# Splitting the emptying of transpose banks between ScalarE and DVE by row half instead of by head

### What is the reference?

```python
def _attn_ref(q, k, v):                    # (4, 8, 1152, 64) each
    q_pool = q.reshape(B, H, S // 2, 2, D).mean(axis=3)
    scores = scale * np.matmul(q_pool, k.transpose(0, 1, 3, 2))
    attn = np.exp(scores - np.max(scores, axis=-1, keepdims=True))
    attn = attn / (np.sum(attn, axis=-1, keepdims=True) + 1e-09)
    return np.matmul(attn, v)

x = attn_out.transpose(0, 2, 1, 3).reshape(B * 576, H * D)
h = x @ w_in;  x = (h * np.cos(h)) @ w_out            # layer 1
h = x @ w_in2; x = np.where(h > 0, h, np.exp(np.minimum(h, 0)) - 1) @ w_out2
```

### Which lines change?

ScalarE emptied both banks of head 1 and DVE both banks of head 0. Now, for both heads, DVE empties the bank of row half 0 and ScalarE that of row half 1. DVE's copy for head 1 is placed after its score drains, in the order of the ring. The waits of the weighted sum name the entries that are emptied last by either engine.

```diff
             def by_act(e):
 
-                return e[0] in ("rest", "k", "q") or e[0] == "big" and e[2] == 1
+                return e[0] in ("rest", "k", "q") or e[0] == "big" and e[3] == 1
...
-                        wait_taken(pe, last_turned(n))
-                        wait_taken(pe, ("big", n, 0, 1))
+                        if half == 0:
+                            wait_taken(pe, ("big", n, 1, 0))
+                            wait_taken(pe, ("big", n, 1, 1))
+                        else:
+                            wait_taken(pe, ("big", n, 0, 0))
+                            wait_taken(pe, ("rest", n))
...
                 def slot(p, i):
                     n = p * SLOTS + i
                     for e in entries(p, i):
-                        if e[0] == "big" and not by_act(e):
+                        if e[0] == "big" and not by_act(e) and e[2] == 0:
                             turned_copy(e)
...
                     for e in entries(p, i):
                         if e[0] == "o":
                             summed(e)
+                        elif e[0] == "big" and not by_act(e) and e[2] == 1:
+                            turned_copy(e)
```

### Where does the old version spend its time?

How to read it: one execution, slowest core, us unless ns; L and a number is a source line. 1 busy time by engine, 2 the same in 40 slices (tenths; PEclk the granted TensorE clock), 3 DMA queues, 4 the chain that set the end, 5 groups by cost and what they waited for, 6 DMA issues and landing times.

```text
span 1324.6 us, 25696 instructions
## 1 busy us (share of the span) xinstructions
PE 1258.6 (95%) x9808; PEld 1103.4 (83%) x9808; DVE 836.2 (63%) x1600; ACT 639.7 (48%) x1201; POOL 516.5 (39%) x581
## 2 busy tenths in 40 slices
PE   4999999999999978999999999998999999999998
PEld 3777777777777758899999999997999999999997
DVE  2777777777777758976767676797343434343432
ACT  3676666766676635543434343556232323232322
POOL 5676667766667537611111111475111111111110
PEclk9899999999999999999999999999999999999999
DMA  3322222322222113300000000232000000000000
GB/s 92 83 61 73 55 56 55 78 69 73 56 55 55 51 30 114 96 1 1 0 0 0 0 0 0 65 107 69 1 10 16 8 16 6 18 1 23 0 24 25
DMA packets 85915, 51.07 MB, mean 39 GB/s; under 512 B 40512, under 2 KB 75328, under 8 KB 85824
## 3 DMA queue, kind: packets, MB, share of 16 engines
q1 hardware_dynamic: 85824, 49.82, 14.0%
HBM read 45.09 MB, written 4.72 MB: 38 GB/s over the span
## 4 chain that ended last, share of the span: by engine, by line
PE 51%; DVE 8%; POOL 2%; issue 1%; ACT 1%; DMA 0%; POOLq 0%; ACTq 0%; DVEq 0%
PE y_ps L812 26%; PE h_ps L789 25%; DVE act_out L978 3%; DVE act_out L985 2%; POOL arg L763 1%; DVE act_out L971 1%; DVE arg L960 1%; DVE act_out L993 1%; POOL w_out_lo L748 0%; DMA stage<-in_moe_w_in_dram 0%; DMA stage<-in_moe_w_out_dram 0%; POOL w_in_lo L748 0%; DVE x_lo L953 0%; ACT w_in_hi L923 0%; ACT act_out L879 0%
## 5 line engine op out<-in xcount | busy, mean ns | idle before, releaser
L789 PE MATMUL h_ps<-x_hi,w_in_hi 128*128 128x384 f32 x768 | 258.6, 337 | 4.2 <-DVE x_lo L953 4.2
L789 PE MATMUL h_ps<-x_hi,w_in_lo 128*128 128x384 f32 x768 | 258.4, 337 | 0.0
L789 PE MATMUL h_ps<-x_lo,w_in_hi 128*128 128x384 f32 x768 | 258.0, 336 | 0.0
L562 DVE TENSOR_SCALAR_CACHE_REDUCE probs<-score_ps 128x1152 f32<-128x1152 f32 x144 | 190.4, 1356 | 85.0 <-PE score_ps L373 85.0
L320 POOL TENSOR_SCALAR probs<-probs,exp_inv 128x1152 f32<-128x1152 f32 x144 | 175.6, 1231 | 145.0 <-DVE exp_inv L554 145.0
L896 ACT ACTIVATE g_hi<-act_out 128x384 fp32r<-128x384 f32 x192 | 100.8, 525 | 245.8 <-DVE act_out L993 204.7
L965 DVE TENSOR_SCALAR arg<-h_ps 128x384 f32<-128x384 f32 x96 | 53.5, 557 | 233.7 <-PE h_ps L789 233.7
L522 ACT ACTIVATE probs<-probs,neg_max 128x1152 f32<-128x1152 f32 x144 | 180.9, 1257 | 28.2 <-DVE probs L562 28.2
L763 POOL TENSOR_SCALAR act_out<-act_out 128x384 f32<-128x384 f32 x96 | 51.1, 533 | 341.8 <-ACT act_out L888 341.8
L412 PEld LDWEIGHTS ring_ps<-ident,probs 64*128 64x128 f32 x2592 | 126.0, 139 | 54.6 <-issue 30.2
L763 POOL TENSOR_SCALAR arg<-arg 128x384 f32<-128x384 f32 x96 | 62.1, 647 | 259.8 <-DVE arg L960 259.8
(11 more groups left out here) (65 smaller groups left out, 2517.9 us busy)
## 6 DMA issues: line engine op xcount, KB each, us to landing
k_raw<-in_k_dram SPq DMA_DIRECT2D x32, 288.0 KB, 4.1
v_raw<-in_v_dram SPq DMA_DIRECT2D x32, 288.0 KB, 3.0
q_raw<-in_q_dram SPq DMA_DIRECT2D x32, 256.0 KB, 3.9
stage<-in_moe_w_in_dram SPq DMA_DIRECT2D x32, 256.0 KB, 3.0
stage<-in_moe_w_out_dram SPq DMA_DIRECT2D x32, 256.0 KB, 2.7
out_dram<-stage SPq DMA_DIRECT2D x12, 192.0 KB, 2.1
out_dram<-stage SPq DMA_DIRECT2D x12, 128.0 KB, 2.3
q_raw<-in_q_dram SPq DMA_DIRECT2D x32, 32.0 KB, 3.8
```

Of the source, the lines that this page charges most:

```text
L562: nc.vector.tensor_scalar(probs[:, r, hd, :], score_ps[:, hd * S:(hd + 1) * S], -SCORE_SCALE, None, ALU.mult, ALU.min, accum_out=neg_max[: ...
L789: last = nc.tensor.matmul(h_ps[:, j % HR, 0:TB], w_in[w][:, c, j * P:(j + 1) * P], x_split[x][:, c, :], start=(i == 0), stop=(i == len(ste ...
```

### What were the times without the change?

| | before |
|---|---|
| time, median of 3 | 1329.11 us |
| the profiled execution's own time | 1326.4 us |
| its span in the trace | 1324.6 us |
| TensorE (PE) busy, whole span | 1258.6 us, 95% |
| VectorE (DVE) busy | 836.2 us, 63% |
| ScalarE (ACT) busy | 639.7 us, 48% |
| GpSimd (POOL) busy | 516.5 us, 39% |
| PE busy from 100 to 500 us (attention) | 377.56 of 400 us |
| DVE / ACT busy there | 294.89 / 266.84 us |
| mean granted clock of TensorE | 0.992 |

### What did the forecast say?

TensorE was taken to set attention's pace, busy 94% from 100 to 500 us. Slot losses of 16 × (2 × 0.99 + 0.52) = 40 us, less about 5 us, gave 1364 us, range 1344 to 1380.

### Faster or slower?

New time over old: 1.0273, so slower.

The kernel went from 1329.78 us (median of 4) to 1365.91 us (median of 4, 1362.87 to 1368.42): a ratio of 1.0273, 95% interval 1.0248 to 1.0298, or 36 us slower. The profiled execution took 1365.81 us, with a span of 1364.0 us.

What follows compares the result with a forecast made beforehand.

Steps and rivals of the forecast that it cites:

- The loop: Attention slots: next transposes wait for DVE's copy behind both drains, starting 0.99 us later; scores, then drains follow, lengthening slots.
- The sizes: Per pair of heads: 0.99 us lost at each of two four-chunk boundaries, 0.52 after five-chunk, nothing without sum; 40 us over 16 pairs.
- The start of the stage: Early attention slots: some wait for GpSimd anyway, hiding part of the loss; about 5 us taken off.
- The gain that didn't come: First head's banks: now emptied in parallel, but no TensorE wait of size ends there; no gain was priced.
- The other side: Second bank's copy overlaps the weighted sum, and 11.9 us of transposes' waits for ScalarE go: 1317 us; chance of faster 0.05.

### Why was the prediction right?

A pair of heads (0 to 15) goes through five slots (0 to 4), one for each tile of queries. In a slot DVE drains the scores from PSUM to SBUF, TensorE transposes the probabilities of an earlier tile into the banks of a ring, and slots 0 to 3 end with a weighted sum of four or five chunks. A boundary is the passage from the transposes of one slot to those of the next.

The main cause: DVE's copy of the second head's first bank stands behind both score drains, and the next slot's transposes need that bank. With the second head alone split by row half the kernel took 1367.22 us, the whole loss (the full change: 1365.91); with the first head alone split it took 1328.88 us, level with the 1328.9 us of the kernel before.

**The loop.** The prediction said that the next slot's transposes wait for DVE's copy, the scores follow the transposes and the next drains follow the scores, so that the slot grows. The trace shows it: after a four-chunk sum it takes 3.35 us from the drains' start to the transposes' start instead of 2.48, and the slot lasts 6.57 us instead of 5.73. With a second copy of 0.60 us put ahead of the first on DVE it was 3.94 us. With DVE's copy moved between the two drains it was 2.49 us, as before the change, though that kernel still took 1356.13 us: the later second drain then delayed the emptying of the weighted sums (0.79 us a pair), and the granted clock fell in the last slot of 12 of pairs 1 to 14.

The Trainium skill ("PSUM — Partial Sum Buffer", section "Engine vs sequencer instructions") says that the queues of ScalarE, VectorE and GpSimd are strictly first in, first out. The trace agrees: the bank was full by about 271.7 and DVE's copy of it began at 273.80, at the end of the drains that stand ahead of it.

**The sizes.** The prediction took 0.99 us for each of the two boundaries of a pair after a four-chunk weighted sum, 0.52 us after the five-chunk one and nothing at the one without a sum: 40 us. Measured were 0.84, 0.22 and 0.11 us: 2.01 us a pair, 32 us. The copy's start was put 0.03 us behind the drain's accumulator read, but it is recorded as starting with that read of 0.08 us; the copy lasts 0.69 us, not 0.65, and the hand-over to TensorE took 0.10 us, not 0.15. Together that makes the 0.87 us between 2.48 and 3.35. After the five-chunk sum the transposes did start 0.38 us later, but the next drains followed 2.72 us after them instead of 2.88. Of these 0.16 us 0.15 lie in the transposes: the scores followed 0.90 us after their start before the change (269.61 to 270.51) and 0.75 us after it (293.44 to 294.19). Why is open.

**The start of the stage.** The prediction took off 5 us, because slots early in the stage wait for GpSimd anyway. That step failed, in its sign: the first pair of heads took 36.5 us instead of 29.9, 6.6 us more. About 3.5 us of this is the wait for DVE's copy. The first pair has no weighted sums that TensorE could do while DVE drains: at its first two boundaries that turn a second head, the transposes start 3.39 and 3.40 us after the drains, where before they started after 2.06 and 1.20 us. The first of the two, before and after:

```profile
31.91 1.36 DVE L562 TENSOR_SCALAR_CACHE_REDUCE probs<-score_ps 128x1152 f32<-128x1152 f32 x1 [0.64 <-PE score_ps L373]
33.97 0.83 PE L412 MATMUL ring_ps<-ident,probs 64*128 64x64 f32 x18 [1.60 <-POOL probs L320]
```

```profile
33.56 1.36 DVE L566 TENSOR_SCALAR_CACHE_REDUCE probs<-score_ps 128x1152 f32<-128x1152 f32 x1 [2.37 <-PE score_ps L373]
...
36.12 0.69 DVE L573 COPY probs_t<-ring_ps 128x512 f32<-128x512 f32 x1
...
36.95 1.11 PE L412 MATMUL ring_ps<-ident,probs 64*128 64x64 f32 x16 [2.58 <-DVE probs_t L573]
```

The wait for GpSimd, which ended last before the change, didn't hide it: in the kernel after GpSimd had normalised these probabilities by 33.82, and DVE's copy ended at 36.81.

The other 3.1 us or so of the first pair are not the wait but slower matmuls. Its slot 1 took 6.80 us instead of 5.07, although no second head had been transposed by then; the same score matmul at the same place, before and after the change:

```profile
30.73 0.39 PE L373 MATMUL score_ps<-k_hi,q_lo 64*128 64x512 f32 x1
```

```profile
31.55 0.62 PE L373 MATMUL score_ps<-k_hi,q_lo 64*128 64x512 f32 x1
```

Such matmuls also last 0.62 us behind a fall of the granted clock (at 208.82, clock 0.53). For the stretch here the windows view gives 1.00, so that TensorE ran at its lower level is argued from the durations. In slot 4, 1.2 us longer, the granted clock itself is 0.57 (52 to 56 us). The length of slot 1 doesn't go with DVE's late copy: with the first head alone split, where DVE copies nothing behind its drains, it took 6.33 us, and with the copy between the drains 5.04.

**The clock.** It was not in the prediction. In pairs 5 and 11 of the profiled run TensorE's granted clock fell at the boundary without a weighted sum, and the slot took 6.8 instead of 5.6 us: 2.4 us in all. So the terms are 32 us in the regular slots, 4.6 us more than that pattern in the first pair (6.6 − 2.0, of which the clock has the larger part) and these 2.4 us of clock, 39 us together, against a measured 39.4 us between the spans. The forecast of 35 us came within 1.1 us of the 36.1 us between the medians in part by luck: a slot price that was too high by 8 us and a missing 12 us (the 5 taken off, the 4.6 and the 2.4) were of opposite sign, and the profiled execution of the kernel before, from which these terms are counted, was 3 us under its median.

**The gain that didn't come.** Emptying the first head's two banks in parallel was forecast to bring little. It brought nothing: alone it gave a ratio of 0.9999 (0.9987 to 1.0011). ScalarE reaches its bank only behind its exponentials, and TensorE needs it 0.69 us after the copies there are done.

**The other side.** The 1317 us case wanted the copy to overlap the weighted sum. The sum is 2.16 or 2.65 us long and starts 0.4 us after the drains do, so it is over 3.05 us after their start at the latest; the copy ends 3.25 us after it, outside either.

### What carries over to other kernels?

An engine that takes its list in order can release a buffer only as early as the work ahead of it in that list lets it: before moving a copy to another engine, find what stands ahead of it there and who waits for the buffer next. Here a copy of 0.60 us was cheap for DVE, which was busy 63% of the time, and still set the pace. Where one slot's drains, transposes and scores form a loop, a price per slot read from a timeline boundary carries over to the whole stage (the slots of pairs 1 to 14 grew alike); the slots at the start, which lack the work that hides waits, have to be priced by themselves, and their length in a single profiled execution also holds the clock of that execution. And moving the work to a better place in the list must be checked against what it then pushes back, as the copy between the drains showed.

### What did the runs show of the hardware?

TensorE's granted clock fell at one boundary of a pair, in some pairs and not in others. In the windows of the kernel after, around the last slot of pair 5 (us, PE busy, the other engines, granted clock, DMA share, GB/s):

```profile
203.40:206.00 2.60, 1.53 (x28) 1.18 (x29) 2.06 (x3) 1.80 (x4) 2.52 (x4) 0.98 0.04 13
206.00:209.50 3.50, 3.50 (x40) 3.35 (x39) 0.92 (x3) 1.78 (x4) 1.45 (x2) 0.53 0.00 0
```

TensorE had been busy for 1.53 of 2.6 us; in the 3.5 us that followed, the clock was 0.53, near the lower level of 1.2 GHz. The kernel before was busy for 1.53 of 2.50 us at the same boundary in one pair, and its clock stayed at 1.00. By the slot times the fall came in 2 of pairs 1 to 14 in the profiled run of the change, in 3 with the second head alone split, in 12 with the copy between the drains and in all 14 with the second copy; each cost about 1.2 us. How busy TensorE was in such a stretch doesn't decide it alone: with the second copy it was busy for only 1.20 of 2.60 us at a boundary after a four-chunk sum, and the clock stayed at 1.00:

```profile
277.50:280.10 2.60, 1.20 (x25) 0.82 (x22) 2.14 (x6) 1.92 (x5) 0.79 (x1) 1.00 1.14 262
280.10:284.00 3.90, 3.78 (x53) 3.12 (x52) 2.33 (x6) 2.11 (x5) 2.79 (x3) 1.00 0.22 55
```

What decides between a boundary with the fall and one without it is left open.

The Trainium skill ("TensorE: Matmul & The Clock Gate", section "Part 1: The HAM clock gate") says that the gate follows how busy the engine has been recently, and that its phase varies between runs. The traces agree in part: in the change the falls come behind the boundary at which TensorE idles most (busy for 1.53 of 2.6 us), and in different pairs of two kernels with the same slot times (5 and 11 with the change; 3, 8 and 14 with the second head alone split); but the boundary with 1.20 of 2.60 us had none.

The profile's name for a wait has to be checked against the timeline. Before the transposes of the kernel after, weight loads and matmuls both counted, it gives:

```profile
its engine sat idle before it (us, times) until:
  issue: 117.2, 168
  DVE probs_t L573: 22.9, 34
```

"Issue" grew from 48.7 to 117.2 us, and 22.9 us are put down to DVE's copy; the timeline shows that at the four-chunk boundary the "issue" time, too, ends 0.10 us after that copy.
